# Turning the mix back in a bank of scores, and interleaving the first expert tile

**Profile.** One profiled execution on the slowest core, in us unless ns is written; L12 is line 12 of the kernel. 1 busy time (PEld: TensorE's weight loads), 2 busy tenths in 40 slices (PEclk: granted clock), 3 DMA queues, 4 the chain that ended last, 5 costly groups with the idle time before them and its releaser, 6 DMA issues.

```text
span 447.4 us, 11059 instructions
## 1 busy us (share of the span) xinstructions
PE 422.8 (95%) x2860; PEld 342.1 (76%) x2861; DVE 279.3 (62%) x829; ACT 217.6 (49%) x576; POOL 98.6 (22%) x154
## 2 busy tenths in 40 slices
PE   6999999999999989799999999999999999999982
PEld 6777687777777767688888888888888888888871
DVE  4887778778879776676776634662667766432230
ACT  3777677676677671434455515422444555111100
POOL 5092065000501201222122222222111122222201
PEclk9999999999999999999999999999999999999997
DMA  9997299269631111166566651660656664111100
GB/s 175 242 257 190 70 270 225 73 195 228 147 74 46 49 26 37 48 235 219 177 206 213 201 180 50 225 234 26 216 188 193 216 206 134 47 47 37 36 35 15
DMA packets 78861, 63.59 MB, mean 142 GB/s; under 512 B 61614, under 2 KB 61614, under 8 KB 78832
## 3 DMA queue, kind: packets, MB, share of 16 engines
q1 hardware_dynamic: 71504, 51.66, 41.1%
q0 software_dynamic: 3520, 10.76, 7.5%
q10 hardware_dynamic: 3808, 0.80, 1.1%
HBM read 53.77 MB, written 10.23 MB: 143 GB/s over the span
## 4 chain that ended last, share of the span: by engine, by line
PE 86%; DVE 7%; DMA 2%; ACT 1%; issue 1%; SPq 0%; POOL 0%; DVEq 0%; POOLq 0%
PE ps L1286 52%; PE ps L1126 7%; PE ps L1158 7%; PE ps L1169 5%; PE ps L1139 4%; PE ps L1303 4%; PE ps L1104 3%; DVE probs L757 2%; PE ps L1279 2%; DMA q_rows<-in_q 2%; DVE kT L769 1%; ACT qT L609 1%; DVE sums_eps L775 1%; PE ps L1193 1%; DVE probsT L325 0%
## 5 line engine op out<-in xcount | busy, mean ns | idle before, releaser
L1286 PE MATMUL ps<-weights_sb,rowsT_hi 128*128 (+1 forms) x336 | 107.8, 402 | 1.4 <-DVE rowsT_lo L1024 1.4
L1286 PE MATMUL ps<-weights_sb,hiddenT_hi 128*128 x320 | 98.6, 389 | 1.2 <-DVE hiddenT_lo L1017 1.2
L695 ACT ACTIVATE hidden<-ps 128x512 f32<-128x512 f32 x20 | 11.9, 597 | 139.7 <-PE ps L1286 100.7
L1037 DVE TENSOR_TENSOR weights_sb<-raw,weights_sb 128x1024 f32 (+1 forms) x56 | 67.2, 1221 | 15.7 <-issue 10.9
L602 ACT ACTIVATE probs<-probs,mins 128x256 f32<-128x256 f32 (+2 forms) x160 | 73.7, 467 | 0.0
L1286 PEld LDWEIGHTS ps<-weights_sb,rowsT_hi 128*128 128x128 f32 x336 | 61.1, 188 | 15.2 <-DVE rowsT_lo L1024 1.6
L1286 PEld LDWEIGHTS ps<-weights_sb,hiddenT_hi 128*128 128x128 f32 x320 | 60.0, 188 | 14.0 <-issue 1.4
L1286 PE MATMUL ps<-weights_sb,rowsT_lo 128*128 (+1 forms) x168 | 66.2, 394 | 0.0
L1286 PE MATMUL ps<-weights_sb,hiddenT_lo 128*128 x160 | 62.4, 390 | 0.0
L1017 DVE TENSOR_TENSOR hiddenT_lo<-ps,hiddenT_hi 128x512 fp32r<-128x512 f32 x40 | 25.8, 686 | 58.0 <-ACT hiddenT_hi L699 58.0
L684 ACT ACTIVATE weights_sb<-raw 128x1024 f32 (+1 forms) x56 | 56.6, 1067 | 0.0
(11 more groups left out here) (152 smaller groups left out, 532.5 us busy)
## 6 DMA issues: line engine op xcount, KB each, us to landing
raw<-in_moe_w SPq DMA_DIRECT2D x64, 512.0 KB, 3.8
q_rows<-in_q SPq DMA_DIRECT2D x16, 256.0 KB, 5.7
v_rows<-in_v SPq DMA_DIRECT2D x16, 256.0 KB, 4.3
x_rows<-x_sb SPq DMA_DIRECT2D x16, 256.0 KB, 4.1
k_rows<-in_k SPq DMA_DIRECT2D x13, 256.0 KB, 5.7
k_rows<-in_k ACTq DMA_DIRECT2D x3, 256.0 KB, 5.8
q_rows<-in_q SPq DMA_DIRECT2D x4, 128.0 KB, 4.1
k_rows<-in_k SPq DMA_DIRECT2D x4, 128.0 KB, 4.4
```

Of the source, the lines that this page charges most:

```text
L1037: vec.tensor_tensor(weights_sb[:, slot, 2 * layer + 1, part].rearrange("p s n -> p (s n)"), raw[:, j, :], weights_sb[:, slot, 2 * layer, p ...
L1286: ins = te.matmul(dst, left[a], right[c], start=first and n == 0, stop=last and n == 2)
```

**Old kernel.**

| | before |
|---|---|
| time, median of 3 runs | 448.68 us |
| time of the profiled execution | 449.06 us |
| its span in the profile | 447.4 us |
| PE (TensorE matmul) busy | 422.8 us, 95% |
| DVE (VectorE) busy | 279.3 us, 62% |
| ACT (ScalarE) busy | 217.6 us, 49% |
| POOL (GpSimd) busy | 98.6 us, 22% |
| granted TensorE clock | 0.994 |

**Reference program.**

```python
# q, k, v: (4, 8, 576, 64) = (B, H, S, D) float32
def _attn_ref(q, k, v):
    window = 128
    scores = 1.0 / np.sqrt(D) * np.matmul(q, k.transpose(0, 1, 3, 2))
    rel = pos[:, None] - pos[None, :]
    slopes = 2.0 ** (-8.0 * (np.arange(H) + 1) / H)
    bias = slopes[:, None, None] * (-np.abs(rel))[None]
    scores = np.where((rel >= 0) & (rel < window), scores + bias[None], -1e9)
    attn = np.exp(scores - np.max(scores, axis=-1, keepdims=True))
    attn = attn / (np.sum(attn, axis=-1, keepdims=True) + 1e-09)
    return np.matmul(attn, v)

# x: (2304, 512), w_gate: (512, 8), w1: (8, 512, 1024), w2: (8, 1024, 512), capacity 576
def _moe_ref(x, w_gate, w1, w2, capacity):
    logits = x @ w_gate
    expert_idx = np.argmax(logits, axis=1)
    probs = softmax(logits);  gate_w = probs[np.arange(N), expert_idx]
    # token i is the next one of its expert e, kept while counts[e] < capacity
    h = np.maximum(np.einsum('ecd,edf->ecf', disp, w1), 0.0)
    y = np.einsum('ecf,efd->ecd', h, w2)
    out[i] = gate_w[i] * y[expert_idx[i], pos[i]]      # where kept, else 0
```

**Modification.**

`back_ps` moves from bank 7 to bank 0 or 2, the even bank of the scores with the parity of the step, which VectorE has read by then. The waits of TensorE go with it: turning back waits for `biased` and no more for `qT_ready`, `kT_ready` or `first_rows_ready`; turning q or k waits for the copy of what was turned before it and no more for `back_kept`; the score waits for `back_kept`. In the early tile the turn of the first half of the hidden layer stands between the chunks of the second half's product, the turn of the second half within the second layer, and the turns of the next rows within the second layer and within the next tile's first layer. ScalarE's and VectorE's programs are put in the matching order: the tables of tiles on VectorE come between and behind the early tile's low halves. Lines that only move with the tables are left out below.

```diff
--- before.py
+++ after.py
@@ -89,7 +89,7 @@
         mixT_ps = ps[:, 6, 0:2 * P].rearrange("p (c s) -> p c s", c=2)
         early_ranks_ps = lambda n: ps[:, 6, 2 * P:2 * P + E * (GROUPS[n][1] - GROUPS[n][0])]
         turn_ps = ps[:, 7, :]
-        back_ps = ps[:, 7, 0:2 * PAIR].rearrange("p (c n) -> p c n", c=2)
+        back_ps = lambda par: ps[:, 2 * par, 0:2 * PAIR].rearrange("p (c n) -> p c n", c=2)
...
                 nc.scalar.activation(first_hidden[:, 512 * half:512 * half + 512], hidden_ps(half),
                                      ACT.Relu).then_inc(first_hidden_ready, 1)
-            first_relu(0)
-            gate_exps(2, *GROUPS[2])
-            first_relu(1)
-            for half in range(2):
+            def first_upper(half):
                 act.wait_ge(first_hidden_turned, half + 1)
                 nc.scalar.activation(first_hiddenT[0][:, 4 * half:4 * half + 4, :],
                                      hiddenT_ps(half).rearrange("p (c s) -> p c s", c=4),
                                      ACT.Copy).then_inc(first_hiddenT_hi, 1)
+            first_relu(0)
+            gate_exps(2, *GROUPS[2])
+            first_upper(0)
+            first_relu(1)
+            first_upper(1)
...
-            for j in range(2):
-                split_hi(0, 1, j)
+            split_hi(0, 1, 0)
             rows_hi(0, 0)
+            split_hi(0, 1, 1)
             split_hi(0, 1, 2)
+            relu(0, 0)
             rows_hi(1, 1)
             split_hi(0, 1, 3)
-            relu(0, 0)
...
                     x_sb[0:r, i, DH * own.start:DH * own.stop].rearrange("p (c t d) -> p c t d", c=2, t=2),
-                    back_ps[0:r, :, 0:P].rearrange("p c (t d) -> p c t d", t=2),
+                    back_ps(kk % 2)[0:r, :, 0:P].rearrange("p c (t d) -> p c t d", t=2),
...
-                    back_ps[0:r, :, P:PAIR].rearrange("p c (t e) -> p c t e", t=2),
+                    back_ps(kk % 2)[0:r, :, P:PAIR].rearrange("p c (t e) -> p c t e", t=2),
                     inverse.broadcast_to([r, 2, 2, E]), ALU.mult).then_inc(back_kept, 1)
...
             vec.scalar_tensor_tensor(out=src_row[:, :], in0=inverse_ps, scalar=float(MIDDLE), in1=above[:, :],
                                      op0=ALU.add, op1=ALU.subtract).then_inc(src_ready, 1)
-            vec.tensor_scalar(is_free[:, :], inverse_ps, 0.0, None, ALU.is_equal)
-            vec.scalar_tensor_tensor(out=src_f[:, :], in0=inverse_ps, scalar=float(MIDDLE), in1=above[:, :],
-                                     op0=ALU.add, op1=ALU.subtract)
...
             def first_lower(half):
                 dve.wait_ge(first_hiddenT_hi, half + 1)
                 upper = first_hiddenT[0][:, 4 * half:4 * half + 4, :].bitcast(F32)
@@ -977,11 +966,25 @@
                                   ALU.subtract).then_inc(first_hiddenT_ready, 1)
             first_lower(0)
-            first_lower(1)
+            vec.tensor_scalar(is_free[:, :], inverse_ps, 0.0, None, ALU.is_equal)
+            vec.scalar_tensor_tensor(out=src_f[:, :], in0=inverse_ps, scalar=float(MIDDLE), in1=above[:, :],
+                                     op0=ALU.add, op1=ALU.subtract)
+            link(vec.tensor_scalar(filled[:, :], late_ranks_ps[:, E * TI:E * TI + E], (P - 1) / 2, ROUND_TO_128,
...
+            link(vec.tensor_tensor_scan(tiles_to[:, :], ones_e[:, :], tiles_of[:, :], 0.0, ALU.mult, ALU.add))
             te = [P, TILES, E]
             link(vec.tensor_tensor(behind[:, :, :], iota_t[:, :].unsqueeze(2).broadcast_to(te),
                                    tiles_to[:, :].unsqueeze(1).broadcast_to(te), ALU.is_ge))
             vec.tensor_reduce(expert_f[:, :], behind[:, :, :], AX.X, ALU.add)
+            first_lower(1)
             link(vec.tensor_tensor(behind_tiles[:, :, :], behind[:, :, :],
                                    tiles_of[:, :].unsqueeze(1).broadcast_to(te), ALU.mult))
...
+            dve.sem_inc(y_ready, 2)
...
+            rows_lo(0, 0)
             link(vec.memset(stage[:, 0:1], 1.0))
             link(vec.tensor_tensor(stage[:, 1:TILES], expert_f[:, 1:TILES], expert_f[:, 0:TILES - 1], ALU.subtract))
...
-            dve.sem_inc(y_ready, 2)
...
-            rows_lo(0, 0)
             link(vec.scalar_tensor_tensor(out=is_free[:, :], in0=is_free[:, :], scalar=float(2 * N), in1=src_f[:, :],
...
             def turn_back(b, kk):
                 i, quad = divmod(kk, 2)
+                pe.wait_ge(biased, min(b * 2 * STEPS + 2 * (kk + 2) + 1, B * 2 * STEPS))
                 pe.wait_ge(mixT_ready, b * STEPS + kk + 1)
                 for c in range(2):
-                    last = te.matmul(back_ps[0:rows[i], c, :], mixT[:, c, 0:rows[i]], eye_wg[:, 2 * quad + c, :],
+                    last = te.matmul(back_ps(kk % 2)[0:rows[i], c, :], mixT[:, c, 0:rows[i]], eye_wg[:, 2 * quad + c, :],
                                      start=True, stop=True)
                 last.then_inc(turned_back, 1)
@@ -1199,16 +1200,15 @@
                     i, quad = divmod(kk, 2)
                     turns = not (last and i + 2 >= TI)
                     tb, ti = b + (i + 2) // TI, (i + 2) % TI
-                    if first and kk == 1:
-                        pe.wait_ge(qT_ready, 3)
-                    if not first or kk >= 2:
-                        wait_alone(pe, back_kept, b * STEPS + kk - 1)
                     if turns and quad == 0:
+                        pe.wait_ge(kT_ready, tb * TI + ti)
                         turn_q(tb, ti)
                     if turns and quad == 1:
+                        pe.wait_ge(qT_ready, tb * TI + ti + 1)
                         turn_k(tb, ti)
                     if last and kk == 2 * TI - 4:
+                        pe.wait_ge(kT_ready, B * TI)
                         pe.wait_ge(first_landed, 16)
                         for c in range(DC):
                             ins = te.transpose(turn_ps[:, c * P:(c + 1) * P], first_rows[:, c * P:(c + 1) * P],
@@ -1219,12 +1219,6 @@
                     if first and kk == 1:
                         pe.wait_ge(wg_landed, 48)
                     if not (first and kk == 0):
-                        if turns and quad == 0:
-                            wait_alone(pe, qT_ready, tb * TI + ti + 1)
-                        if turns and quad == 1:
-                            wait_alone(pe, kT_ready, tb * TI + ti + 1)
-                        if last and kk == 2 * TI - 4:
-                            pe.wait_ge(first_rows_ready, 1)
                         turn_back(b + (kk - 1) // STEPS, (kk - 1) % STEPS)
                     if last and kk == 2:
@@ -1243,6 +1237,8 @@
                         own_unit(early_ranks_ps(n), lo, hi, True)
                         add_counts(early_ranks_ps(n), hi, range(hi - 1), False, True).then_inc(ranked, 1)
                     if not (last and kk + 2 >= STEPS):
+                        if not first or kk >= 2:
+                            pe.wait_ge(back_kept, b * STEPS + kk - 1)
                         score(b + (kk + 2) // STEPS, (kk + 2) % STEPS)
                     if last and kk == 2:
                         pe.wait_ge(first_kept, 1)
@@ -1290,12 +1286,15 @@
                 return weights_sb[:, slot if isinstance(slot, slice) else bass.ds(slot, 1), kind,
                                   at:at + size].rearrange("p s n -> p (s n)")
-            def first_layer(half, j, slot):
-                for c in range(DC):
+            def first_layer_chunks(half, j, slot, chunks):
+                for c in chunks:
                     at = F * c + 512 * half
                     last = product(hidden_ps(half), [part[:, c, :] for part in rowsT[j]],
                                    [weights(slot, kind, at, 512) for kind in (0, 1)], c == 0, c == DC - 1)
-                last.then_inc(hidden_done, 1)
+                return last
+            def first_layer(half, j, slot):
+                first_layer_chunks(half, j, slot, range(DC)).then_inc(hidden_done, 1)
             def turn_hidden(j):
                 for half in range(2):
@@ -1318,19 +1317,27 @@
                 return pe.value_load(expert_i[0:1, bass.ds(t, 1)], min_val=0, max_val=E - 1)
             def first_tile_chunks(half, chunks):
+                return first_layer_chunks(half, 0, slice(0, 1), chunks)
+            def turn_first_hidden(half):
+                pe.wait_ge(first_hidden_ready, half + 1)
+                for c in range(4):
+                    last = te.transpose(hiddenT_ps(half)[:, c * P:(c + 1) * P],
+                                        first_hidden[:, (4 * half + c) * P:(4 * half + c + 1) * P], ident[:, :])
+                last.then_inc(first_hidden_turned, 1)
+            def first_second_layer(chunks):
                 for c in chunks:
-                    last = product(hidden_ps(half), [part[:, c, :] for part in rowsT[0]],
-                                   [weights(slice(0, 1), kind, F * c + 512 * half, 512) for kind in (0, 1)],
-                                   c == 0, c == DC - 1)
```

(42 more changed lines are left out.)

**Effect.** New time over old: 0.9714, so faster.

| | before | after |
|---|---|---|
| time, median | 449.11 us (4 runs) | 436.31 us (4 runs, 436.00 to 436.56) |
| time of the profiled execution | 449.06 us | 436.13 us |
| its span | 447.4 us | 434.4 us |
| PE busy | 422.8 us | 418.4 us |
| DVE busy | 279.3 us | 276.9 us |

The ratio is 0.9714, with a 95% interval of 0.9699 to 0.9728: 12.8 us less. The last two lines of the table are starts in TensorE's timelines. The attention gave 11.5 us (170.46 less 158.96), the early tile and tile 0 another 1.45 us (25.66 us less 24.21 us for the stretch between the two matmuls), and nothing came of the loop, which takes 251.2 us to the end of the span in both.

The account below looks back on a forecast made before the run. TensorE was taken to bound the kernel, with savings possible only ahead of the expert loop. Terms of 3 + 1.1 + 2.3 = 6.4 us saved gave a forecast of 442.3 us, range 439.5 to 445.5 us.

Parts of the forecast that it names:

- the early tile's rows: In the attention, one wait of 1.4 us until the early tile's rows were split would go, saving 1.1 us.
- the part behind the attention: From early tile to loop, moved turns and interleaved halves would hide waits for split rows and hidden layer, saving about 2.3 us.
- the waits for kT: In the attention batches, turning the mix back would no longer wait for VectorE's kT copy, saving 3 of 4.8 us.
- VectorE's lateness: In batches with routing, VectorE, busy 19.50 of 23 us, causes part of the kT waits; only 3 of 4.8 us counted.
- 1.4 us, 0.7 us and as much again: Behind the attention: 1.4 us wait for split rows, 0.7 us for the split hidden layer, about as much around the turns.
- the way to the slower side: VectorE sets the batches' pace, the wait moves to the mix, later gathers or tables cost 2 to 3 us; slower: chance 0.03.
- the waits would vanish and not move: At the mix, 0.67 us of slack after the probsT copy against a mean kT wait of 0.48 us should absorb most waits.
- The new wait for the scores: In the attention, the added wait for the next step's scores to be read should nearly always be met; no size given.

**Why the prediction had the right mechanism and half the size.**

The forecast was 442.3 us, with 439.5 to 445.5 us as the range; the kernel took 436.31 us, 12.8 us less than before and not 6.4 us.

**The main cause.** TensorE no longer waits, before it turns the mix back, for the copies of kT and qT (the transposed k and q, which shared a bank with the mix). With these two waits put back alone the kernel took 446.72 us, 10.4 of the 12.8 us. With every wait of the old attention put back, and the mix still in the bank of scores, it took 448.82 us: the bank matters only by the waits that it makes needless. The parts, as the runs that put them back measured them, add up to more than the gain: 10.4 us for these two, 0.9 us for the wait for `back_kept`, 1.2 us for the early tile's rows and 1.3 us for the part behind the attention make 13.8 us. The change also brings waits of its own: with all the old ones put back the early tile began at 171.87 us, 1.41 us later than in the kernel before (170.46 us). What the new waits cost alone was not measured.

**The step that failed.** The mechanism was right; the step that failed is the size of one term of the sum. The prediction put the waits for kT at 3 us, from a row of 4.8 us of idle time in ten waits, and the waits for qT at nothing. With the kT wait put back alone the kernel took 444.31 us: this term is 8.0 us and not 3 us, and with qT 10.4 us. Three things went wrong in it.

- *The row of idle time was taken as the most that the waits could cost.* It leaves out the overlap between groups of matmuls and the slower start behind a stop. In one step the wait cost 0.81 us where the trace named 0.55 us; in another it cost 0.18 us where it named none; over all 18 steps 3.2 of 8.6 us stood in no row. The weight loads' own waits, 7.0 us, were nearer.
- *The small waits were left out.* Those for qT, 0.8 us by the row, were not in the sum; with them put back alone the kernel took 438.10 us, 1.8 us more than the kernel after. Nor were those for `back_kept`, 1.0 us by the row; with them put back alone it took 437.23 us, 0.9 us more.
- *A discount was made for VectorE's lateness.* From 4.8 us the prediction went down to 3 us, because VectorE was busy for 19.50 of 23 us in a batch with routing and might be late at the next place. No wait moved to that place. Part of VectorE's idle time was itself a wait for TensorE. These are VectorE's waits in the kernel before, for the turned-back mix and for the scores:

```profile
...
DVE x_sb L789 <- PE ps L1169: 7.8, 16, 1.8
...
DVE probs L757 <- PE ps L1126: 5.8, 17, 0.9
```

In the kernel after:

```profile
...
DVE x_sb L792 <- PE ps L1170: 3.7, 8, 1.8
...
DVE probs L760 <- PE ps L1126: 2.6, 7, 0.9
```

With TensorE's wait for kT put back alone they are 5.2 us in 14 and 5.9 us in 15 again. So a wait of TensorE makes VectorE wait behind it; how much of the 8.0 us comes of this was not measured.

**The early tile's rows in the attention** (1.1 of 1.4 us). With the waits for qT, kT, `back_kept` and these rows all put back the kernel took 2.1 us more than with qT and kT alone; `back_kept` alone took 0.9 us. That leaves about 1.2 us for this term, as a difference of four medians, which the spread of the runs could move by half a microsecond and more. The traces of the first two of these kernels say a little more: in the one step that has this wait, it is 3.10 us from the start of turning the probabilities to the start of the scores with it (158.72 to 161.82 us) and 1.46 us without (158.46 to 159.92 us), a difference of 1.64 us. The term was about right.

**The part behind the attention** (2.3 us). With the old order there the kernel took 437.60 us, so it is worth 1.3 us. The items that the prediction names, 1.4 us, 0.7 us and as much again, make 2.8 us and not 2.3 us, and about that much was saved at first: 2.1 us from the early tile's first matmul to its second layer (11.76 us before, 9.67 us after), and then 0.6 us up to tile 0. But 1.2 us were given back between tile 0 and the loop, where a new wait of 1.3 us appeared. The sum had no such wait; only the way to the slower side had the loop's first tile held up, by gathers or tables. Five experiments at this place took away the row that names the low rows, and none is shown to be faster than the kernel after, so what TensorE waits for there stays open; its own program at the loop's entry, with three loads of numbers, is a suspect that no run excludes.

**That the waits would vanish and not move** was right. The mix, where the prediction read a slack of 0.67 us, waited for probsT for 0.3 us in all. The copies are late by little: with the same wait for kT placed behind the turning back the kernel took 437.79 us, 1.5 us more than the kernel after and not 8.0 us. **The new wait for the scores** was nearly always met, as said: the matmuls that turn the mix back have no row of waits left. **The way to the slower side** (VectorE sets the pace, and gathers or tables hold up the loop by 2 to 3 us, for about 450 us) did not happen: the gathers of the first two tiles began at 169.76 and 175.06 us and not at 181.27 and 186.60 us, as far ahead as everything else.

**What to carry to other kernels.**

Where one buffer has two uses, look for another that has just been read: the gain is the order of waits that the shared one forces. To price a wait in a stream of matmuls, compare the starts of the groups in steps with and without it, and look at the weight loads' waits too. The matmuls' idle row can say far too little: 4.8 us where 8.0 us were measured, 0.8 us where 1.8 us were, though for `back_kept` it said 1.0 us where 0.9 us were. And do not discount for the second engine before you have seen whom it waits for. Ask also what the shortened path will meet next: here 1.2 us were lost again at the loop's entry.

**What the runs showed of the hardware.**

- The first matmul behind a stop takes longer. The group that turns the mix back, four matmuls with 144 columns, took 0.76 us behind a wait and 0.66 us in the flow, all at a granted clock of 1.00 in the stretches shown; single ones of this line took 286 ns at the median and 390 ns at most. The Trainium skill, TensorE: Matmul & The Clock Gate, Step-by-step: what each phase is for, says that the drain of one matmul overlaps the fill of the next, and that an isolated one cannot hide it. The trace agrees: with the wait the overlap of 0.17 us (52.18 + 0.60 = 52.78, less 52.61) is gone and the next group is 0.10 us longer.
- PE's busy time fell by 4.4 us (422.8 to 418.4 us) with the same 2860 matmuls, at a granted clock of 0.994 and 0.993; with the kT wait alone put back it was 422.0 us. Busy time thus holds part of the waits.
- A register load on an engine's sequencer is not of one length: VectorE's load of the number of tiles took 0.30, 0.97 and 1.12 us in three kernels that have it at the same place of its program.
